# Order of TensorE's work inside an attention step: the product with v before the scores

### What does this kernel compute?

```python
q_assign = np.argmax(np.einsum('bhsd,hcd->bhsc', q_n, c_n), axis=-1)
k_assign = np.argmax(np.einsum('bhsd,hcd->bhsc', k_n, c_n), axis=-1)
mask = q_assign[:, :, :, None] == k_assign[:, :, None, :]
scores = scale * np.matmul(q, k.transpose(0, 1, 3, 2))
scores = np.where(mask, scores, -1000000000.0)
scores = scores - np.max(scores, axis=-1, keepdims=True)
attn = np.exp(scores)
attn = attn / (np.sum(attn, axis=-1, keepdims=True) + 1e-09)
return np.matmul(attn, v).astype(np.float32)
...
h = x @ w_in                                    # layer 1, 512 -> 2048
g = np.maximum(h, 0.0) + np.log1p(np.exp(-np.abs(h)))
return (g @ w_out).astype(np.float32)
...
h = x @ w_in                                    # layer 2
g = h * np.clip(h + 3.0, 0.0, 6.0) / 6.0
return (g @ w_out).astype(np.float32)
```

### Which lines change?

In each attention step the piece of the product with v moves from behind the scores to between the turning and the scores. What each instruction computes, the buffers and the other engines' programs stay as they are.

```diff
                 for j in range(NT):
                     g = NT * n + j
                     turn_probs(g)
+                    if j >= HALF_TILES:
+                        out_product(n, 0, j - HALF_TILES)
+                    elif n:
+                        out_product(n - 1, 1, j)
                     if g + 2 < TILES:
                         if n + 2 < NH and j < 2:
                             score(g + 2, extra=lambda: similarities(n + 2, j))
...
                     else:
                         pe.wait_ge(x_lo_ready, PAIRS // 2)
                         first_product(0, 0, g + 2 - TILES, g + 2 - TILES)
-                    if j >= HALF_TILES:
-                        out_product(n, 0, j - HALF_TILES)
-                    elif n:
-                        out_product(n - 1, 1, j)
```

### What did one profiled run look like?

One profiled execution on the slowest core, in us unless ns is written; L12 is line 12 of the kernel. 1 busy time (PEld: TensorE's weight loads), 2 busy tenths in 40 slices (PEclk: granted clock), 3 DMA queues, 4 the chain that ended last, 5 costly groups with the idle time before them and its releaser, 6 DMA issues.

```text
span 803.4 us, 12600 instructions
## 1 busy us (share of the span) xinstructions
PE 776.0 (97%) x3945; PEld 659.4 (82%) x3945; DVE 460.7 (57%) x849; ACT 331.7 (41%) x621; POOL 396.2 (49%) x323
## 2 busy tenths in 40 slices
PE   6899999999899999998999899999999999999997
PEld 5789898898788887887888788887888888888885
DVE  3488888889688456454444544455444444444442
ACT  2487878887688522342333433331111211121111
POOL 2535675666497075534454444435544454454451
PEclk9999999999999999999999999999999999999999
DMA  7176776768662423232323223233233433224311
GB/s 203 44 180 153 180 184 144 187 164 242 161 152 59 136 79 96 88 105 79 105 79 104 92 91 102 81 105 104 82 102 105 134 102 104 90 94 157 97 34 53
DMA packets 53244, 93.46 MB, mean 116 GB/s; under 512 B 9680, under 2 KB 16336, under 8 KB 53200
## 3 DMA queue, kind: packets, MB, share of 16 engines
q1 hardware_dynamic: 52944, 92.32, 40.6%
q10 hardware_dynamic: 256, 0.59, 0.3%
HBM read 64.52 MB, written 4.77 MB: 86 GB/s over the span
## 4 chain that ended last, share of the span: by engine, by line
PE 87%; ACT 3%; issue 3%; DMA 2%; SPq 2%; DVE 2%; POOL 1%; ACTq 0%; DVEq 0%; POOLq 0%
PE pt_ps L962 23%; PE s_ps L943 11%; PE s_ps L944 11%; PE s_ps L945 11%; PE o_ps L962 8%; PE pt_ps L912 8%; PE o_ps L930 6%; PE s_ps L896 4%; PE s_ps L898 3%; PE s_ps L867 2%; ACT probs L593 2%; DMA oh_dram<-oh_rows 1%; ACT tops_t L577 1%; DMA ka<-oh_dram 1%; POOL w_out_lo L545 1%
## 5 line engine op out<-in xcount | busy, mean ns | idle before, releaser
L544 POOL TENSOR_TENSOR w_in_lo<-w_in_raw,w_in_hi 128x512 fp32r<-128x512 f32 x92 | 118.5, 1288 | 285.2 <-DVE w_out_hi L771 285.2
L943 PE MATMUL s_ps<-x_hi,w_in_hi 128*128 128x512 f32 (+1 forms) x384 | 150.8, 393 | 6.3 <-POOL w_out_lo L545 4.7
L944 PE MATMUL s_ps<-x_lo,w_in_hi 128*128 128x512 f32 (+1 forms) x384 | 150.1, 391 | 0.0
L945 PE MATMUL s_ps<-x_hi,w_in_lo 128*128 128x512 f32 (+1 forms) x384 | 150.0, 391 | 0.0
L655 ACT ACTIVATE act_b<-s_ps,three 128x512 f32<-128x512 f32 x48 | 33.1, 689 | 216.0 <-PE s_ps L945 216.0
L545 POOL TENSOR_TENSOR w_out_lo<-w_out_raw,w_out_hi 128x512 fp32r<-128x512 f32 x92 | 119.2, 1296 | 0.0
L755 DVE TENSOR_TENSOR p_lo<-pt_ps,p_hi 128x512 fp32r<-128x512 f32 x144 | 97.0, 682 | 23.8 <-ACT p_hi L602 22.5
L823 DVE SCALAR_TENSOR_TENSOR hid_f<-act_b,s_ps 128x512 f32<-128x512 f32 x48 | 33.0, 688 | 133.6 <-ACT act_b L655 133.6
L821 DVE SCALAR_TENSOR_TENSOR hid_f<-s_ps,act_b 128x512 f32<-128x512 f32 x48 | 33.2, 692 | 130.2 <-ACT act_b L650 130.2
L602 ACT ACTIVATE p_hi<-pt_ps 128x512 fp32r<-128x512 f32 x144 | 85.8, 597 | 51.6 <-PE pt_ps L912 51.5
L749 DVE TENSOR_REDUCE neg_max<-s_ps 128x1 f32<-128x768 f32 x96 | 91.1, 949 | 8.0 <-PE s_ps L898 8.0
(11 more groups left out here) (114 smaller groups left out, 1393.7 us busy)
## 6 DMA issues: line engine op xcount, KB each, us to landing
w_in_raw<-in_w_in SPq DMA_DIRECT2D x96, 256.0 KB, 2.6
w_out_raw<-in_w_out SPq DMA_DIRECT2D x96, 256.0 KB, 2.8
qk_raw<-in_qk SPq DMA_DIRECT2D x16, 384.0 KB, 3.5
v_raw<-in_v SPq DMA_DIRECT2D x16, 192.0 KB, 3.9
qa<-qk_hi SPq DMA_DIRECT2D x16, 192.0 KB, 3.2
qb<-qk_hi SPq DMA_DIRECT2D x16, 192.0 KB, 3.5
inv_all<-inv_dram SPq DMA_DIRECT2D x16, 192.0 KB, 3.7
o_low<-o_sb SPq DMA_DIRECT2D x16, 192.0 KB, 2.9
```

The costliest lines, as they stand in the source:

```text
L544: pool.tensor_tensor(w_in_lo[:, s], w_in_raw[:, s], w_in_hi[:, s].bitcast(f32), ALU.subtract).then_inc(wl_ready, 1)
L943: pe.matmul(h_ps[j], w_in_hi[:, j, d], hi, start=d == 0, stop=False)
L944: pe.matmul(h_ps[j], w_in_hi[:, j, d], lo, start=False, stop=False)
L945: last = pe.matmul(h_ps[j], w_in_lo[:, j, d], hi, start=False, stop=d == DT - 1)
```

### What were the times without the change?

| | before |
|---|---|
| median of 3 runs | 804.1 us (803.25 to 804.88) |
| the profiled execution | 805.12 us, of which the span is 803.4 us |
| TensorE matmul busy | 776.0 us, 97% of the span |
| VectorE, ScalarE, GpSimd busy | 460.7, 331.7, 396.2 us |
| chain that ended last, TensorE's share | 87% |
| turning (L912) idle before, for probabilities | 3.6 us in all |
| scores (L896) idle before, for a DMA | 6.6 us in all |

### Faster or slower?

The edit cost 1.0% of the run time.

The changed kernel takes 812.03 us (median of 4 runs, 811.25 to 813.17) against 803.68 us (803.25 to 804.88) for the kernel before on the same chip: a ratio of 1.0103, with a 95% interval of 1.0085 to 1.0120. The profiled execution took 811.85 us, with a span of 810.0 us, 6.6 us longer than the span before.

What follows compares the result with a forecast made beforehand. TensorE, busy 24.59 of 25 us, was taken to set the attention's pace only just. Thirteen heads times 0.6 us, about 8 us, less some 0.7 us at a DMA wait, led to 811.5 us, between 804.5 and 816.

Steps and rivals of the forecast that it cites:

- the slack of the path from scores to turning: Attention: scores ending about 0.70 us later delay a turning only where the path through row maximum and exponential has no slack.
- the main wait: Start of a head: the turning that came at 168.62 was to come some 0.5 to 0.75 us later.
- Where that path starts: VectorE waits 0.35 us for tile 2's scores, then works without a gap until tile 3's maximum, so it starts later.
- The second wait: Tile 0's piece wants its PSUM right after the turning, before its copy out ends: 0.1 to 0.2 us more.
- The sum: Heads 1 to 13 have both waits: 13 times 0.6 us, about 8 us, less some 0.7 us at a DMA wait.
- The DMA wait: Attention: the moved piece fills a wait for a DMA, giving back some 0.7 us.
- The other side: VectorE and ScalarE absorb later scores, pieces fill TensorE's waits: about 802 us; faster by over 0.2% 0.07, within 0.2% 0.10.

### Why was the prediction right, and where its reasons were off?

**The main cause.** The change puts 0.70 us of other work (one piece of the product with v) ahead of every score tile, and for one tile in six most of that delay reaches TensorE. The scores of tile 3, made in the step of tile 1, pass through the reduction of the similarities, the row maximum and the exponential before tile 3 can be turned. This path took 2.69 us before and 2.61 us after. Before, TensorE had two pieces of the product with v to do in that time; after, only one, so it stands idle. The distance from the turning of tile 2 to that of tile 3 grew from 2.17 to 2.72 us, 0.55 of the 0.79 us by which a head became longer. Three runs show it from three sides. With the new order in the step of tile 1 alone, that distance was 2.77 us and the kernel took 807.13 us (803.15 before), 4.0 of the 8.35 us that the whole change costs. With the old order put back in that step alone it was 2.23 us, though all other steps kept the new order, and the kernel took 808.56 us. With VectorE's 0.5 us of similarities taken off the path and TensorE's order left as changed it was 2.22 us, and the kernel took 807.68 us.

**The time: right.** 811.5 us were forecast and 812.03 us measured, against 803.68 us for the kernel before. The argument that TensorE sets the pace with hardly any room, and that a change that only moves work can lose time through the slack of the path from scores to turning, held.

**The size of the main wait: right.** A turning of tile 3 some 0.5 to 0.75 us later was forecast; 0.55 us were measured.

**Where that path starts: wrong.** The prediction let it begin with tile 2's scores, after which VectorE was to have work without a gap until tile 3's maximum. That held in the one head that was read, head 9, where a small addition to the row sums took 0.57 us on VectorE. In head 8 of the same trace the addition took 0.16 us, and VectorE waited 0.44 us for the scores of tile 3:

```profile
150.05 0.16 DVE L761 TENSOR_SCALAR row_sum<-row_sum 128x6 f32<-128x6 f32 x1
...
151.45 0.26 DVE L730 TENSOR_REDUCE sim_max<-s_ps 128x6 f32<-128x96 f32 x1 [0.44 <-PE s_ps L898]
```

After the change it waited 0.43 us there. The new order in the step of tile 1 alone, with tile 2's scores early, lengthens that distance by the full 0.60 us. So the path starts with the scores of tile 3 themselves. The step that failed was to take one head's VectorE queue for the rule.

**The second wait: right.** The piece of tile 0 was forecast to wait 0.1 to 0.2 us for the copy out of its PSUM. The copy ended at 152.72 and the piece started at 152.87, and the distance from turning 0 to turning 1 grew by 0.16 us. With the old order in the steps of tiles 0 and 1 it was back within 0.02 us.

**The sum: right by errors that cancel, and so by luck.** Thirteen heads were put at 0.6 us, which is 8 us, less 0.7 us where the moved piece fills a wait for a DMA. The trace has 13 times 0.79, or 10.3 us, since the two waits had to be added and 0.08 us between turnings 4 and 5 had not been foreseen. The DMA wait, in head 11, where TensorE waits for the one-hot rows of the next head, gave back 4.0 us rather than 0.7. Another 1.9 us of the attention were in no term: 0.8 us in heads 7, 12 and 13, and 1.1 us outside heads 1 to 13. In the kernel before, the timeline around that wait and after it reads:

```profile
204.28 0.59 PE L896 MATMUL s_ps<-ka,qa 112*128 112x512 f32 x2 [3.11 <-DMA ka<-oh_dram]
...
205.99 1.48 PE L912 MATMUL pt_ps<-ident,probs 128*128 128x128 f32 x6
```

After the change, the timeline of the same step reads:

```profile
211.38 0.58 PE L896 MATMUL s_ps<-ka,qa 112*128 112x512 f32 x2 [0.95 <-ACT probs L593]
...
212.16 0.82 PE L912 MATMUL pt_ps<-ident,probs 128*128 128x128 f32 x6
```

The wait shrank from 3.11 to 0.95 us: the piece now lies in it, the slower head asks for the rows later, and the scores that wait for them also started sooner (13.1 us into the head against 14.1). The profile names ScalarE at the second wait, but the exponential that these scores need had ended at 208.55, so it is read as the same DMA: the load was issued at 209.32 and landed 1.9 us later, just before 211.38. Some 1.3 of the 4.0 us are the clock: the turning after the long wait took 1.48 us in place of 0.82, and the step that it begins 3.54 us before against 2.23 after. Another 0.3 us are the addition to the row sums, which took 1.07 us in head 11 before and 0.16 after.

**The other side: not seen.** The forecast of 802 us needed VectorE and ScalarE to absorb the later scores. For tiles 0, 1, 4 and 5 they nearly do: ScalarE had no idle time before their exponentials (head 8). Before that of tile 2 it now waits 0.71 us for the row maximum, but this turning had waited on TensorE's own work until 0.80 us after its exponential, and after the change it still came without idle time of TensorE. For tile 3 they do not.

**A cost that was not foreseen.** With only the steps of tiles 2 to 5 changed, the kernel took 805.74 us (803.15 before), and heads 3 and 9 were 0.8 to 0.9 us longer than the others. With the addition to the row sums left out as well it took 803.50 us, and those heads took the usual 14.6 us. There the new order had moved GpSimd's work in time, so that this addition, which ended only with a GpSimd instruction, took 1.58 us in place of 0.57 in head 9. The trace of the whole change has the same cost once: in head 13 the addition took 1.79 us, and the distance from turning 2 to turning 3 was 3.82 us.

### What carries over to other kernels?

Before reordering an engine that sets the pace, measure for each result the time from its end to the use that comes back through other engines, and count the independent work that lies between the two on the engine itself. Moving such work ahead of the producer takes it out of that interval; where path and filler were equal, as with the 2.69 us here, nearly its whole length becomes a wait (0.55 of 0.70 us). Look at every distinct step of the pattern and at more than one period: here one step of six carried most of a head's loss (0.55 of 0.79 us), and one head's queue was not like the next one's.

### What did the runs show of the hardware that was not expected?

VectorE's addition to a 128x6 tile took 0.16 us where GpSimd did not run, and up to 1.79 us where it began during an instruction of GpSimd. In the six traces that have it, 36 of the 96 additions took longer than 0.16 us, and each of the 36 ended 0.02 to 0.04 us after the GpSimd instruction during which it began. In the kernel before these are heads 3, 5, 7, 9, 11, 13 and 15, with 0.53 to 1.07 us. VectorE's row maximum took 0.94 to 0.96 us beside GpSimd and without it. The Trainium skill, "SBUF — State Buffer", section "Who interferes with whom", says that a `tensor_scalar` of VectorE can take the port pair that VectorE shares with GpSimd, where its operands allow it, and that the one that comes second is then held until the other's instruction ends, while a `tensor_reduce` never contends. The trace agrees, with 1.58 us and an end at 166.68 beside GpSimd's 166.65.

A wait of TensorE can cost more than its own length, and not every time. In the kernel before, the granted clock over 190 to 215 us was 0.93 of full; after the 3.11 us wait it was 0.50 from 206 to 208.5 us (1.2 in place of 2.4 GHz), and the turning there took 1.48 us in place of 0.82. The step that this turning begins took 3.54 us in place of 2.24. After the change the wait was 0.95 us and the granted clock 1.00. In the layers of the kernel before, a wait of 2.11 us was followed by a clock of 0.50 at one place (366 to 369 us) and of 1.00 at another (after 456 us). The windows view of the kernel before (length, busy time of TensorE, its weight loads, VectorE, ScalarE and GpSimd, granted clock, DMA share, GB/s):

```profile
190.00:215.00 25.00, 21.68 (x142) 20.01 (x142) 18.21 (x33) 16.37 (x35) 13.64 (x10) 0.93 0.78 215
```

The same stretch of the kernel after:

```profile
190.00:215.00 25.00, 22.90 (x155) 20.23 (x153) 19.53 (x34) 19.43 (x41) 19.23 (x14) 1.00 0.83 233
```

The first matmul of a piece that follows a turning is shown with 0.42 us in place of 0.34, and the next starts 0.26 us after it in place of 0.18. The step itself is not longer for it (3 to 4: 2.28 us against 2.29), so this is no part of the loss.
